# Order of work around the first two expert halves of an attention, SiLU and expert-mixture kernel

## The edit

Six orders are changed; what is computed stays. GpSimd makes the four low parts of half 0's output weights before, and no longer after, its maximum over the partitions. ScalarE casts the last two of the four pieces of those weights inside cell 0 of half 0, and no longer in the last step of the stage before. VectorE makes one operand sum (`x_sums(1, 1)`) inside cell 0 and negates the maximum after cell 3. TensorE issues the column sums of seven of the rounds in the middle of a later output tile, and no longer between tiles. The nine scalings of expert 0's output are put behind the first three cells of half 2, three to each. For that VectorE's expert 1 (halves 2 and 3) is written out ahead of the loop, which begins at expert 2.

```diff
-            def expert_down(he, slot, at):
+            def expert_down(he, slot, at, round_=None):
 ...
                 for f in range(UF):
                     last = three_passes(ps_down[:, at % DBANKS, :], h_hi[:, f, toks], h_lo[:, f, toks],
                                         wd_hi[:, slot, f, :], wd_lo[:, slot, f, :], f == 0, f == UF - 1)
+                    if round_ is not None and f == UF // 2 - 1:
+                        column_sums(round_)
 ...
             for at in range(TT):
-                expert_down(0, 0, at)
-                if at % 2:
-                    column_sums(at // 2)
+                expert_down(0, 0, at, at // 2 - 1 if at >= 2 and at % 2 == 0 else None)
 ...
             for at in range(TT):
-                expert_down(1, 1, at)
-                if at in (2, 4, 6):
-                    column_sums(4 + at // 2)
+                expert_down(1, 1, at, 4 + at // 2 if at in (3, 5, 7) else None)
 ...
-                split_pieces(pieces_at(step, 0))
+                if step < ALL + 22:
+                    split_pieces(pieces_at(step, 0))
                 if 0 <= step - 1 < ALL:
                     penalise(step - 1)
-                split_pieces(pieces_at(step, 1))
+                if step < ALL + 22:
+                    split_pieces(pieces_at(step, 1))
 ...
                     if first and cell == 0:
                         x_high(1, 3)
+                        split_pieces(pieces_at(ALL + 22, 0))
                         x_high(1, 4)
+                        split_pieces(pieces_at(ALL + 22, 1))
 ...
             dve.wait_ge(acc_added, KD * QUARTERS)
-            x_sums(1, 1)
 ...
-            def cell_sums(he, cell):
+            def cell_sums(he, cell, operand=None):
 ...
                 add(part[H22], bank[3], part[U3])
+                if operand is not None:
+                    x_sums(1, operand)
 ...
-            cell_sums(0, 0)
+            cell_sums(0, 0, 1)
 ...
             cell_sums(0, 2)
+            cell_sums(0, 3)
             dve.wait_ge(all_max, 1)
             dve.tensor_scalar(top[:, 2:3], top[:, 1:2], -1.0, None, ALU.mult).then_inc(all_max, 1)
-            cell_sums(0, 3)
 ...
-            for at in range(TT):
-                scale_tile(at)
-            with dve.Fori(1, E) as e:
+            for cell in range(len(CELLS)):
+                cell_sums(HALVES, cell)
+                for at in range(3 * cell, min(3 * cell + 3, TT)):
+                    scale_tile(at)
+            expert_column(1)
+            for at in range(TT):
+                add_tile(HALVES, at)
+            expert(HALVES + 1)
+            with dve.Fori(2, E) as e:
 ...
             w1_lows(0)
+            w2_lows(0, 0)
             pool.wait_ge(lane_max, 1)
             pool.partition_all_reduce(top[:, 1:2], top[:, 0:1], P, bass.bass_isa.ReduceOp.max).then_inc(all_max, 1)
-            w2_lows(0, 0)
```

More of the change, by code:

```diff
@@ L1265, in add_tile @@
                     dve.tensor_scalar(y_acc[:, t, :], bank, 1.0, None, ALU.mult).then_inc(y_added, 1)
-                elif isinstance(he, int):
+                elif isinstance(he, int) and he == 1:
                     dve.wait_ge(y_added, at + 1)
```

## The computation

```python
x = attention(q, k, v)          # 2 x 8 heads, 576 tokens, only the 32 largest scores of a row kept
h = x @ w_in                    # 1152 tokens, 512 -> 2048
x = (h * sigmoid(h)) @ w_out    # 2048 -> 512
logits = x @ w_gate             # 1152 x 8
P = np.exp(logits - logits.max())
for _ in range(8):
    P /= P.sum(1, keepdims=True) + 1e-09
    P /= P.sum(0, keepdims=True) + 1e-09
    P *= N / E                  # N = 1152, E = 8
out = 0
for e in range(8):              # every expert sees every token
    out += P[:, e:e + 1] * (np.maximum(x @ w1[e], 0.0) @ w2[e])   # 512 -> 1024 -> 512
```

## Where the time went without the edit

| | before |
|---|---|
| median of 3 runs (lowest to highest) | 1261.03 us (1259.86 to 1262.58) |
| the profiled execution's own time | 1258.54 us |
| its span in the profile | 1256.7 us |
| granted TensorE clock, mean | 0.999 |
| busy: PE, DVE, ACT, POOL | 1212.2, 776.9, 541.1, 625.9 us |
| share of the chain that ended last: PE, POOL, DVE, issue | 75%, 9%, 6%, 6% |

### Profiler output for the unedited kernel

The page is one execution under the profiler, slowest core; times in us unless marked ns, Lnnn a source line. Parts: engine busy times, 40 slices in busy tenths (PEclk is TensorE's granted clock), DMA queues, the critical chain, the costliest instruction groups (busy, mean ns, idle before and its releaser), DMA issues.

```text
span 1256.7 us, 25267 instructions
## 1 busy us (share of the span) xinstructions
PE 1212.2 (96%) x8475; PEld 1073.4 (85%) x8475; DVE 776.9 (62%) x2314; ACT 541.1 (43%) x1289; POOL 625.9 (50%) x579
## 2 busy tenths in 40 slices
PE   6999999999999999899999999999999999999998
PEld 5777887887888898697898998998998998998997
DVE  5888989889898436666643543543543543543543
ACT  4777767777677434322322412412412412412410
POOL 4998767657666435716236236236236236326310
PEclk9999999999999999999999999999999999999999
DMA  4774756636545561202022022011011022022001
GB/s 133 254 270 145 283 173 225 228 104 219 200 153 207 219 251 34 74 29 68 1 68 68 0 67 67 0 67 67 0 67 67 0 67 67 0 67 67 0 0 75
DMA packets 72942, 130.25 MB, mean 104 GB/s; under 512 B 42017, under 2 KB 42017, under 8 KB 63649
## 3 DMA queue, kind: packets, MB, share of 16 engines
q1 hardware_dynamic: 72864, 129.27, 29.6%
HBM read 110.12 MB, written 19.14 MB: 103 GB/s over the span
## 4 chain that ended last, share of the span: by engine, by line
PE 75%; POOL 9%; issue 6%; DVE 6%; ACT 2%; DMA 0%; SPq 0%; DVEq 0%; ACTq 0%; POOLq 0%
PE banks L485 23%; PE banks L487 22%; PE banks L486 22%; PE banks L521 2%; POOL probs L1384 2%; PE banks L554 2%; PE banks L530 1%; POOL wd_lo L1347 1%; POOL lower L1397 1%; POOL lower L1391 1%; POOL g_lo L1342 1%; DVE upper_left L1032 1%; PE banks L547 1%; POOL wu_lo L1347 1%; POOL w_lo L1357 1%
## 5 line engine op out<-in xcount | busy, mean ns | idle before, releaser
L1357 POOL TENSOR_TENSOR w_lo<-wu_raw,w_hi 128x512 fp32r<-128x512 f32 x64 | 83.2, 1311 | 391.3 <-ACT w_hi L887 391.3
L485 PE MATMUL banks<-xo_lo,w_hi 128*128 128x288 f32 x896 | 265.8, 297 | 3.7 <-DVE parts_f L1193 2.9
L486 PE MATMUL banks<-xo_hi,w_lo 128*128 128x288 f32 x896 | 264.4, 295 | 0.0
L487 PE MATMUL banks<-xo_hi,w_hi 128*128 128x288 f32 x896 | 263.5, 294 | 0.0
L1272 DVE SCALAR_TENSOR_TENSOR x<-banks,plan_e,x 128x512 f32<-128x512 f32 x126 | 94.6, 751 | 239.3 <-PE banks L487 239.3
L485 PE MATMUL banks<-wd_lo,h_hi 128*128 128x512 f32 x576 | 225.7, 392 | 3.9 <-POOL wd_lo L1347 3.9
L487 PE MATMUL banks<-wd_hi,h_hi 128*128 128x512 f32 x576 | 224.9, 390 | 0.0
L486 PE MATMUL banks<-wd_hi,h_lo 128*128 128x512 f32 x576 | 224.8, 390 | 0.0
L1193 DVE TENSOR_TENSOR parts_f<-banks,parts_f 128x288 f32<-128x288 f32 x320 | 145.5, 456 | 74.2 <-PE banks L487 73.3
L952 ACT ACTIVATE h_hi<-parts_f 128x288 fp32r<-128x288 f32 x192 | 85.0, 444 | 238.4 <-DVE parts_f L1193 238.4
L485 PEld LDWEIGHTS banks<-xo_lo,w_hi 128*128 128x128 f32 x896 | 168.0, 187 | 5.9 <-issue 2.9
(11 more groups left out here) (128 smaller groups left out, 2453.1 us busy)
## 6 DMA issues: line engine op xcount, KB each, us to landing
wu_raw<-in_moe_w_dram SPq DMA_DIRECT2D x32, 512.0 KB, 3.9
wd_raw<-in_moe_w_dram SPq DMA_DIRECT2D x32, 512.0 KB, 4.1
wu_hi<-kept_up_hi SPq DMA_DIRECT2D x14, 1024.0 KB, 5.5
wu_lo<-kept_up_lo SPq DMA_DIRECT2D x14, 1024.0 KB, 8.4
wd_hi<-kept_down_hi SPq DMA_DIRECT2D x14, 1024.0 KB, 6.1
wd_lo<-kept_down_lo SPq DMA_DIRECT2D x14, 1024.0 KB, 8.6
q_nat<-in_q_dram SPq DMA_DIRECT2D x64, 72.0 KB, 2.1
wu_raw<-in_moe_w_in_dram SPq DMA_DIRECT2D x8, 512.0 KB, 5.0
```

What stands on the lines that cost most here:

```text
L485: pe.matmul(to, a_hi, b_lo, start=first, stop=False, skip_group_check=added)
L486: pe.matmul(to, a_lo, b_hi, start=False, stop=False, skip_group_check=added)
L487: return pe.matmul(to, a_hi, b_hi, start=False, stop=last, skip_group_check=added)
L1357: pool.tensor_tensor(w1_lo[:, i], w1_operand(i), w1_hi[:, i].bitcast(F32), ALU.subtract).then_inc(lo_split["up"], 1)
```

## Measured

The edit saved 1.0% of the run time.

The changed kernel takes 1247.84 us in the median (1247.27 to 1248.44, 4 runs) against 1260.44 us of the kernel before in the same comparison: a ratio of 0.9898, 95% interval 0.9885 to 0.9911, or 12.6 us less. The profiled execution took 1247.27 us, with a span of 1245.2 us against 1256.7.

What follows compares the result with a forecast made beforehand. The prediction took TensorE to bound the kernel from the first expert half on, its standstills between 440 and 620 us being what counts. Its terms, 3.9 + 1.5 + 2.3 + 1.8 - 1.0 = 8.5 us, gave 1252.5 us, between 1249.3 and 1257.0.

Steps and rivals of the forecast that it cites:

- The long wait goes whole, and the clock behind it comes back: TensorE's wait for GpSimd's low parts of half 0's output weights vanishes, 3.9 us, and the lowered clock behind it recovers, 1.5 us.
- The column sums save 2.3 of the 2.9 us of listed waits: Issuing column sums in mid tile gives VectorE's row step half a tile more, saving 2.3 of TensorE's 2.9 us over five sums.
- remainder of 0.6 us for the first round: Column-sum wait expected to stay, 0.6 us, since the first round starts later against TensorE than before.
- The scalings save 1.8 us of a wait of 2.0: Spreading the scalings ahead of half 2's first cell sums saves 1.8 us of TensorE's 2.0 us wait for VectorE.
- GpSimd beside VectorE costs 1.0 us: GpSimd's 5.40 us of low parts now fall beside VectorE's cells 0 and 1, and three scalings may delay a cell: 1.0 us.
- The sum was subtracted from the median, but read from one profile: The forecast's total gain over all its terms, 8.5 us, giving a predicted time of 1252.5 us.

## Afterwards

### Why the prediction fell short

The main cause of the gain is that TensorE no longer stands still at three places around the first two expert halves. GpSimd's low parts, made ahead of its reduction, took away a wait of 3.95 us and the half-rate clock behind it (1.42 us). The column sums took away 4.3 us, the scalings with the copy of the plan's column 2.14 us. About 1.2 us came back where GpSimd now holds up VectorE. That is 10.6 us of the 11.5 us between the two profiles; the other 0.9 us is a lead that the changed kernel's profile has from its first 30 us on, ahead of all that the change moves; whether it belongs to the change isn't shown.

- *The long wait goes whole, and the clock behind it comes back (3.9 + 1.5 us).* Right. With the low parts moved alone, the kernel before took 1255.9 us and not 1261.2, and the wait was gone. With products of the identity in the wait and nothing moved, the matmuls behind it started every 0.23 us and not every 0.43, which made the clock's part 1.42 us.
- *The column sums save 2.3 of the 2.9 us of listed waits.* This is the step that failed: the mechanism was right, its size was not. All of the waits went, and a standstill costs more than the profile lists as wait. With the sums alone put back between the tiles of the changed kernel, the listed waits were 2.6 us, but TensorE's stages took 4.5 us longer; from the kernel before to the changed one the sums gave 2.17 us (3.59 less 1.42 for the clock) in half 0 and 2.11 us in half 1, 4.3 us. Each sum on which TensorE waited cost 0.27 us beyond its wait, because the stream of matmuls stops and starts again: the sum starts later behind the last matmul, and the next matmul later behind the sum, than in a stream that runs on. Five such stops and the 2.9 us give 4.3 us. The prediction took the waits for the whole cost, and kept a remainder of 0.6 us for the first round, which didn't come.
- *The scalings save 1.8 us of a wait of 2.0.* Nearly right: 2.14 us. With the nine in a row again the cells of half 2 took 1.5 us longer; the other 0.6 us lies in the copy of the plan's column and the start of VectorE's loop behind it, which the prediction overlooked.
- *GpSimd beside VectorE costs 1.0 us.* Right: half 0's cells took 1.17 us more than before without the long wait. In the changed kernel two operand low parts of VectorE took 3.60 us beside GpSimd's last two, and TensorE waited 1.59 us for the sums behind them. With the casts and the sum back in their old place the cells took as long, with a fall of the clock in place of that wait; no gain from moving them is shown.
- *The sum was subtracted from the median, but read from one profile.* That profile was of a favourable execution. Of 22 executions of the kernel before whose clock is known, three had a mean clock of 0.999 and took 1258.5 us, seven had 0.997 (1259.1 to 1261.2 us), ten 0.996 (1260.8 to 1262.3 us) and two 0.995 (1263.2 and 1263.9 us); of the changed kernel's four, three had 1.000 and took 1247.3 to 1248.1 us. The profiles with one fall of the clock (a stretch of a few us at half speed) show a mean of 0.999, those with two 0.997, so 0.996 would be three falls (an estimate). Over the profiles of both kernels and of the six variants, the clock fell behind the long wait (the kernel before), in half 0's cells (three profiles), in half 2's cells (two, each a form of the kernel before with its wait of 2.03 us) and about 424 us, ahead of the change (three); each fall cost 1.1 to 1.5 us. So the median execution of the kernel before loses more at the low clock than its profile shows, and the change takes away some of the waits behind which that happens. Which falls make up the further 1 to 2 us isn't shown: no slower execution of the kernel before was profiled.

The measured terms add up to 10.6 us and the prediction's to 8.5: about 2 us from the column sums and 0.3 us from the scalings, with the costs 0.2 us higher. Of the measured 12.6 us, that leaves 2.0 us: the lead of 0.9 us from the first 30 us, and about 1 us by which, to go by the mean clocks, the median execution of the kernel before lost more at the low clock than its profile. Together these put the time, 1247.8 us, below the range, whose lower end was 1249.3.

### What to carry to other kernels

A standstill of the engine that sets the time is worth more than the wait that the profile lists: add the restart for each (0.27 us here) and the clock behind the longer ones, and compare the clock of the profiled execution with that of the others before a sum from its rows is taken off the median. A small matmul that needs another engine's result is best issued where that result has surely come; half a tile later was enough, and whether it stands in mid tile or between tiles made no difference. Low parts on GpSimd ahead of a wait of its own cost little (1.2 us for a wait of 3.95 us and its clock here), but beside VectorE's operations on two SBUF operands they hold these up.

### What the runs showed of the hardware

The clock's fall behind a wait isn't the same in every execution. Behind the wait of 2.03 us in half 2 it stayed at 1.00 in the profile of the kernel before (cells 24.84 us) and fell in two others (26.19 and 26.20 us). Behind the wait of 1.6 us in half 0 it stayed up in the changed kernel and fell when the column sums or the scalings were put back (0.57 and 0.64 over 4 us), though up to there these kernels do the same. Some 2 us behind a wait of 0.78 us, which all eight profiles have about 422 us into the span, it fell in three. Matmuls of 288 columns then started every 0.24 us and not every 0.13: the lower of the two levels, 1.2 GHz and not 2.4. The Trainium skill, "TensorE: Matmul & The Clock Gate", section "HAM oscillation — how this bites in real kernels", describes a wait after which TensorE starts at half rate again; the rows agree for the wait of 3.95 us, and show that for waits of 0.8, 1.6 and 2.0 us it happens in some executions only.

GpSimd's reduction over the partitions shows as 0.38 us of work, but the next GpSimd instruction started only 7.61 us behind it in the changed kernel, and 6.72 us before.
